# Linear-attention front end: whole scores copied one group later on ScalarE, and the state's product split by head

### Which function is being tuned?

```python
for t in range(S):                                  # attention: B,H,S,D = 4,8,768,48
    kt, vt, rt = (k[:, :, t], v[:, :, t], r[:, :, t])
    cur = np.einsum('bhd,bhe->bhde', u[None] * kt, vt)
    y[:, :, t] = np.einsum('bhd,bhde->bhe', rt, state + cur)
    state = w[None, :, :, None] * state + np.einsum('bhd,bhe->bhde', kt, vt)
...
for e in range(E):                                  # 4 experts, 384 -> 1024 -> 384
    h = np.maximum(x @ w1[e], 0.0)
    out += p[:, e:e + 1] * (h @ w2[e])
...
h = x @ w_in                                        # 384 -> 2048 -> 384
g = h * np.cos(h)
return (g @ w_out).astype(np.float32)
```

### What was edited?

On ScalarE the copy of the whole scores of a group moves behind the merges of the next group, and the scaling of r for both late levels stands together, behind it. A last copy follows the last group. On TensorE the product with the state, one matmul with 112 stationary columns (two heads of 48 and a gap of 16), becomes two matmuls of 48 columns, one for each head. Since the gap's rows of `ps_y` are then written by no product, two of the filling matmuls before the first group write both of its banks.

```diff
+            def whole_scores(c, q):
+
+                act.wait_ge(merged_dve, RING + 4 * (4 * c + q + 1))
+                for j in range(2):
+                    rows = slice(j * HC, (j + 1) * HC)
+                    nc.scalar.activation(a_sb[q % 2][rows, :, rows], a_half[q % 2][rows, :, :],
+                                         ACT.Copy).then_inc(a_done, 1)
...
-                for i in range(LATE - 1):
-                    if more:
-                        late_r(c, q + 1, i)
-
-                act.wait_ge(merged_dve, RING + 4 * (4 * c + q + 1))
-                for j in range(2):
-                    rows = slice(j * HC, (j + 1) * HC)
-                    nc.scalar.activation(a[rows, :, rows], half[rows, :, :], ACT.Copy).then_inc(a_done, 1)
+                if not (isinstance(c, int) and c == 0 and q == 0):
+                    whole_scores(c if q else c - 1, q - 1 if q else Q - 1)
                 if more:
                     bonus_k(c, q + 1)
-                    late_r(c, q + 1, LATE - 1)
+                    for i in range(LATE):
+                        late_r(c, q + 1, i)
...
+            whole_scores(NC - 1, Q - 1)
             split_x(NC - 2, KT - 1)
...
-                for _ in range(times):
-                    nc.tensor.matmul(ps_y[1], a_sb[1][:, 0, :], a_sb[1][:, 0:B, :].rearrange("p a c -> p (a c)"),
+                for i in range(times):
+                    nc.tensor.matmul(ps_y[i % 2 if times > 1 else 1], a_sb[1][:, 0, :], a_sb[1][:, 0:B, :].rearrange("p a c -> p (a c)"),
                                      start=True, stop=True)
...
-                    nc.tensor.matmul(ps_y[q % 2][0:PR, cols], state[:, q, a, 0:PR], r_st[q % 2][:, a, :],
-                                     start=True, stop=False, skip_group_check=True)
+                    for par in range(2):
+                        at_head = par * HP
+                        nc.tensor.matmul(ps_y[q % 2][at_head:at_head + D, cols],
+                                         state[:, q, a, at_head:at_head + D], r_st[q % 2][:, a, :],
+                                         start=True, stop=False, skip_group_check=True)
```

### Where does the old version spend its time?

One profiled execution on the slowest core, in us unless ns is written; L12 is line 12 of the kernel. 1 busy time (PEld: TensorE's weight loads), 2 busy tenths in 40 slices (PEclk: granted clock), 3 DMA queues, 4 the chain that ended last, 5 costly groups with the idle time before them and its releaser, 6 DMA issues.

```text
span 1508.5 us, 25021 instructions
## 1 busy us (share of the span) xinstructions
PE 1427.5 (95%) x8982; PEld 1144.5 (76%) x8982; DVE 850.3 (56%) x1063; ACT 656.2 (43%) x1207; POOL 419.1 (28%) x321
## 2 busy tenths in 40 slices
PE   7777776899999999999999999999999999999998
PEld 4666565578888888888888888888877888888886
DVE  8566566433433343333334333434489989899887
ACT  5776777522111111111111111112267777777775
POOL 6666575321011010110110101101144434344333
PEclk9999999899999999999999999999999999999999
DMA  4444444211111011001110110111100000000011
GB/s 177 157 141 150 168 148 148 87 47 35 35 37 41 14 36 41 14 35 39 37 35 14 42 35 14 35 42 35 35 0 21 21 0 21 21 21 0 1 63 63
DMA packets 24119, 79.40 MB, mean 53 GB/s; under 512 B 3984, under 2 KB 4112, under 8 KB 21008
## 3 DMA queue, kind: packets, MB, share of 16 engines
q1 hardware_dynamic: 23936, 78.91, 15.6%
q10 hardware_dynamic: 144, 0.00, 0.0%
HBM read 69.41 MB, written 4.77 MB: 49 GB/s over the span
## 4 chain that ended last, share of the span: by engine, by line
PE 81%; ACT 7%; issue 6%; DVE 5%; DVEq 0%; ACTq 0%; POOL 0%; POOLq 0%
PE ps L1035 40%; PE ps L1045 39%; ACT a_half L524 3%; DVE a_half L749 2%; ACT r_late L483 2%; ACT a_sb L518 1%; DVE a_half L731 1%; PE ps L1008 1%; DVE k_sc L710 1%; PE ps L1012 1%; PE ps L990 1%; ACT ku L492 1%; ACT a_sb L536 0%; ACT y_sb L499 0%; PE ps L919 0%
## 5 line engine op out<-in xcount | busy, mean ns | idle before, releaser
L1035 PE MATMUL ps<-x_hi,w_split 128*128 (+1 forms) x1728 | 588.8, 394 | 1.9 <-DVE h_lo L781 1.9
L1045 PE MATMUL ps<-h_hi,w_split 128*128 128x512 f32 x1728 | 581.7, 390 | 3.2 <-POOL h_lo L443 3.2
L781 DVE SCALAR_TENSOR_TENSOR h_lo<-ps,h_hi 128x512 fp32r<-128x512 f32 x192 | 132.7, 692 | 496.6 <-ACT h_hi L602 496.3
L602 ACT ACTIVATE h_hi<-ps 128x512 fp32r<-128x512 f32 x192 | 115.3, 601 | 641.0 <-PE ps L1035 641.0
L1045 PEld LDWEIGHTS ps<-h_hi,w_split 128*128 128x128 f32 x1728 | 324.2, 188 | 81.9 <-POOL h_lo L443 7.1
L1035 PEld LDWEIGHTS ps<-x_hi,w_split 128*128 128x128 f32 x1728 | 323.7, 187 | 80.2 <-DVE h_lo L781 2.2
L1035 PE MATMUL ps<-x_lo,w_split 128*128 (+1 forms) x864 | 340.7, 394 | 0.0
L1045 PE MATMUL ps<-h_lo,w_split 128*128 128x512 f32 x864 | 339.6, 393 | 0.0
L407 POOL TENSOR_TENSOR w_split<-w_raw,w_split 128x512 f32 (+1 forms) x72 | 102.3, 1422 | 703.9 <-ACT w_split L550 703.9
L443 POOL TENSOR_TENSOR h_lo<-h_ang,h_hi 128x512 fp32r<-128x512 f32 x96 | 126.2, 1315 | 263.9 <-ACT h_hi L624 263.9
L1035 PEld LDWEIGHTS ps<-x_lo,w_split 128*128 128x128 f32 x864 | 162.0, 188 | 37.9
(11 more groups left out here) (76 smaller groups left out, 1116.8 us busy)
## 6 DMA issues: line engine op xcount, KB each, us to landing
rk<-rk_groups SPq DMA_DIRECT2D x24, 1280.0 KB, 5.6
p_bc<-p_rows SPq DMA_DIRECT2D x48, 256.0 KB, 3.2
w_raw<-w_up SPq DMA_DIRECT2D x12, 768.0 KB, 5.1
w_raw<-w_dn SPq DMA_DIRECT2D x12, 768.0 KB, 5.5
vv<-v_groups SPq DMA_DIRECT2D x24, 256.0 KB, 3.6
out<-acc SPq DMA_DIRECT2D x5, 768.0 KB, 3.7
x_raw<-y_sb SPq DMA_DIRECT2D x36, 96.0 KB, 2.3
x_raw<-y_sb SPq DMA_DIRECT2D x12, 64.0 KB, 2.0
```

The source lines that it names most:

```text
L602: nc.scalar.activation(h_hi[k % HB][:, :], ps[:, k % 2, :], ACT.Relu).then_inc(relu_hi, 1)
L781: nc.vector.scalar_tensor_tensor(h_lo[k % HB][:, :], ps[:, k % 2, :], 0.0, h_hi[k % HB][:, :].bitcast(F32), ALU.max, ALU.subtract).then_in ...
L1035: last = nc.tensor.matmul(ps[:, k % 2, :], up(parity, w, i, k % FT), x[:, i, ds(col, TB)], start=i == 0 and n == 0, stop=i == KT - 1 and n ...
L1045: last = nc.tensor.matmul(ps_acc[half][:, m, :], down(parity, w, ft, m), h[k % HB][:, :], start=ft == 0 and n == 0, stop=ft == FT - 1 and ...
```

### How fast was the old version?

| | |
|---|---|
| median of 3 runs | 1512.54 us (1509.92 to 1513.51) |
| profiled execution | 1510.28 us, span 1508.5 us |
| granted clock, mean of the span | 0.985 |
| TensorE busy | 1427.5 us, 95% |
| VectorE, ScalarE, GpSimd busy | 850.3, 656.2 and 419.1 us |
| chain that ended last | TensorE 81%, ScalarE 7%, issue 6%, VectorE 5% |

### What was expected?

ScalarE's work was taken to bound the attention: 8.7 us a turn plus some 0.8 us of waits makes 9.5 us, 2.1 us less; over 22 turns 46 us, so 1466 us, range 1450 to 1488 us.

### Did it help?

The kernel now needs 3.2% less time.

The changed kernel took 1463.82 us (median of 4 runs, 1461.79 to 1465.57); the kernel before, run beside it, 1513.03 us. The ratio is 0.9678, with a 95% interval of 0.9658 to 0.9698: 49 us less. The forecast was 1466 us with a range of 1450 to 1488.

What follows compares the result with a forecast made beforehand.

Steps and rivals of the forecast that it cites:

- the ring of ScalarE and VectorE: In the attention, waits between ScalarE and VectorE set the pace: 11.59 us a turn, of which ScalarE idles 2.97 us.
- ScalarE's work as the next floor: In the attention, ScalarE keeps all its work, busy 17.34 of 23 us, so a turn cannot fall below 8.7 us.
- The 0.8 us a turn: Allowance above ScalarE's 8.7 us for waits such as TensorE's for the later copy, giving 9.5 us a turn.
- the 0.6 us forecast: TensorE idles 0.6 us a turn: values need a 1.28 us copy, with only 0.69 us of work meanwhile.
- its 7.7 us a turn: VectorE's work in one attention turn, from 15.37 of 23 us busy in the profile before.
- 2.1 us a turn over 22 turns: Forecast gain in the attention: turns of 9.5 us, 2.1 us less each, 46 us in all.
- The split product as 0 on the path: Splitting the state's product gains TensorE a few tenths of a us a group, hidden by ScalarE's bound; counted 0.
- The strongest other side: TensorE's 0.6 us wait and 1.2 us of unoverlapped products lengthen the ring: up to 43 us more, about 1555 us; slower 0.05.

### Why the time was right and the account only half

The main cause of the outcome: the new order on ScalarE alone takes the whole gain. With the order alone the kernel took 1462.76 us, with order and split 1463.82 us, with the split alone 1511.01 us, and before 1512 to 1513 us. The copy of the whole scores had waited 2.9 us in each group for VectorE's merges, and ScalarE's next merges stood behind it; put one group later it waits 0.8 us in 16 groups. The turn of a group fell from 11.89 to 9.98 us.

Point by point:

- That the ring of ScalarE and VectorE paces the attention, and that the wait for VectorE's merges comes out of it: right. The rows of ScalarE's idle time ahead of the copy show it, 46.4 us in 16 groups before and 0.8 us after.
- ScalarE's work as the next floor, 8.7 us a turn from its busy share: right as a floor, and wrong as what binds. With three quarters of GpSimd's scaling of r left out, the turn was 8.61 us on average, and ScalarE was busy 17.09 of 17.67 us in two turns. In the changed kernel itself the floor is VectorE's, busy 19.32 of 20 us. With 0.71 us of work added to ScalarE in each turn the kernel took 1457.12 us, no more than without; in turns without long holds some 0.2 us of it showed.
- The 0.8 us a turn added to that floor for TensorE's waits for the later copy: the step that failed. The turn did end above ScalarE's floor, by 1.3 us, but for another reason. The wait for the copy exists (0.63 us a turn where ScalarE paces, against the 0.6 us forecast) but was 1.9 us in 16 turns of the changed kernel. What filled the gap is VectorE: the prediction took its 7.7 us a turn from the rows of before as if they would stay. The order moved VectorE's scalings of k beside GpSimd's scalings of r (11 of 70 before, 45 of 79 after, in the same 160 us), and the mean of one went from 560 to 1033 ns; five a turn make 2.4 us, and 7.7 + 2.4 = 10.1 is about the turn measured. With GpSimd's scalings of r cut to a quarter the scalings of k took 569 ns, and the kernel 1432.43 us. So some 31 us more lie behind GpSimd's work beside VectorE.
- That the total came out so near is in part luck: a gap of about a microsecond above ScalarE's work was forecast for one reason and came for another. 2.1 us a turn over 22 turns were forecast, 1.9 us over 23 turns measured.
- The split product as 0 on the path: right. Its size was far off: a few tenths of a us a group were forecast. In the timeline one batch of the block of values (one product with the state, one pair with the scores) started 0.76 us after the batch before it (228.80 and 229.56 us), and 0.44 us with the split (201.56 and 202.00 us): 1.3 us a group. TensorE waits for VectorE meanwhile, so it is not seen in the time.
- The strongest other side, two products that do not overlap and lengthen the ring: neither happened. TensorE's wait for the copy was 1.9 us in 16 turns, and the pairs overlap: four matmul records with the state, of a mean 278 ns each, stand in 0.40 us.

The pages behind this: the Trainium skill, page "SBUF — State Buffer", section "Who interferes with whom", has VectorE and GpSimd share one pair of SBUF ports under an exclusive lock, where the loser stands still and does not share. This case agrees: a scaling of k, which reads two SBUF tensors, took 5.82 us in place of about 0.42 and ended 0.3 us after GpSimd's row of instructions. The page speaks of one instruction that holds the lock; here the wait went over a row of four to five, and the measurement decides. With the new order alone no scaling took over 1.50 us between 66 and 226 us, about the length of one scaling of r. The Trainium skill, page "TensorEngine Tiling (Array Packing)", section "Key Properties", says that a change of tiling mode drains TensorE; the block of values changed between 112 and 48 columns in each batch before and does not now. The 0.76 and 0.44 us fit that, but no run here separates the drain from the overlap of the pairs.

### What carries over to other kernels?

When a wait is taken out of a ring, the next floor is not the busy time of the other engines as it stands in the old profile: what moves in time will run beside other work. Look for instructions of the second engine whose durations vary at one shape (here 0.41 to 1.37 us for one scaling of k already before), find what ran beside the long ones, and ask whether the new order brings more of them there. And where an engine's program has a copy that waits for a neighbour, try it behind the work that this neighbour needs next: here that alone gave the 49 us.

### What did the hardware show unexpectedly?

A VectorE instruction of 0.28 to 0.42 us can be held for a whole row of GpSimd instructions, not only for one: 5.69, 5.82 and 5.92 us in one profile of the changed kernel, each ending within 1 us of the end of GpSimd's four scalings of r (4.9 to 5.0 us). It is not the rule: the profile of the new order alone has no such hold past its first 30 us, and no run here shows when it comes. The mask merges, which read their scores from PSUM and the mask from SBUF, kept their 0.43 to 0.76 us beside the same GpSimd work.
